# The next gate and skip matrix multiplied into the down weights of the first mixture

**Profile.** The page is one execution under the profiler, slowest core; times in us unless marked ns, Lnnn a source line. Parts: engine busy times, 40 slices in busy tenths (PEclk is TensorE's granted clock), DMA queues, the critical chain, the costliest instruction groups (busy, mean ns, idle before and its releaser), DMA issues. The chain is left out here.

```text
span 2353.5 us, 45919 instructions
## 1 busy us (share of the span) xinstructions
PE 2149.0 (91%) x13061; PEld 1805.9 (77%) x13062; DVE 1142.2 (49%) x2902; ACT 743.8 (32%) x1398; POOL 613.9 (26%) x629
## 2 busy tenths in 40 slices
PE   5999999999846999999899999999999299999996
PEld 2567566756635999999899998999899288898885
DVE  0344344434443565555655555565555446454553
ACT  1221332122113343433434333343333134332331
POOL 0030442144340223322332223322332212111111
PEclk7997999799967999999999999999999699999998
DMA  8866777676632121211212111121112123232311
GB/s 241 246 173 172 205 209 187 184 211 203 171 83 68 46 72 39 69 60 45 72 40 69 52 63 55 57 71 36 50 39 74 52 76 101 90 106 80 94 46 46
DMA packets 170897, 238.41 MB, mean 101 GB/s; under 512 B 21099, under 2 KB 141632, under 8 KB 170479
## 3 DMA queue, kind: packets, MB, share of 16 engines
q1 hardware_dynamic: 119471, 166.73, 24.8%
q0 software_dynamic: 29760, 50.81, 6.8%
q10 hardware_dynamic: 21632, 20.45, 3.1%
HBM read 137.75 MB, written 126.64 MB: 112 GB/s over the span
## 5 line engine op out<-in xcount | busy, mean ns | idle before, releaser
L1333 PE MATMUL mix_p_o<-mix_w_hi,mix_h_hi 128*128 128x256 f32 x1855 | 538.6, 290 | 14.2 <-DVE mix_rows L1264 6.6
L1333 PE MATMUL mix_p_o<-mix_w_lo,mix_h_hi 128*128 128x256 f32 x1832 | 518.0, 283 | 0.0
L1333 PE MATMUL mix_p_o<-mix_w_hi,mix_h_lo 128*128 128x256 f32 x1832 | 516.4, 282 | 0.0
L1051 POOL DMA_INDIRECT out<-mix_rows,mix_out_idx x252 | 251.2, 997 | 455.5 <-DVE mix_rows L1264 382.3
L1333 PEld LDWEIGHTS mix_p_o<-mix_w_hi,mix_h_hi 128*128 128x128 f32 x1855 | 350.6, 189 | 21.2 <-DVE mix_rows L1264 7.8
L1047 POOL DMA_INDIRECT region<-mix_rows,mix_next_idx x168 | 165.2, 983 | 761.1 <-DVE mix_rows L1262 716.1
L1333 PEld LDWEIGHTS mix_p_o<-mix_w_hi,mix_h_lo 128*128 128x128 f32 x1832 | 346.4, 189 | 2.5
L1333 PEld LDWEIGHTS mix_p_o<-mix_w_lo,mix_h_hi 128*128 128x128 f32 x1832 | 345.4, 189 | 0.0
L444 POOL DMA_INDIRECT region<-rows,idx x192 | 192.2, 1001 | 508.8 <-issue 508.8
L1108 ACT ACTIVATE mix_h_hi<-mix_p_h 128x512 fp32r<-128x512 f32 x252 | 150.6, 598 | 318.4 <-PE mix_p_h L1312 316.6
L1222 DVE SCALAR_TENSOR_TENSOR mix_h_lo<-mix_p_t,mix_h_hi 128x512 fp32r<-128x512 f32 x252 | 170.3, 689 | 125.0 <-ACT mix_h_hi L1108 120.6
(11 more groups left out here) (174 smaller groups left out, 3161.4 us busy)
## 6 DMA issues: line engine op xcount, KB each, us to landing
mix_xin<-region SPq DMA_DIRECT2D x65, 520.0 KB, 3.8
stage<-w SPq DMA_DIRECT2D x32, 1024.0 KB, 5.4
stage<-x_t SPq DMA_DIRECT2D x48, 416.0 KB
a_dram<-a_out SPq DMA_DIRECT2D x48, 416.0 KB
c_dram<-c_out ACTq DMA_DIRECT2D x104, 192.0 KB, 2.1
rows<-c_dram SPq DMA_DIRECT2D x48, 416.0 KB
b_in<-a_dram SPq DMA_DIRECT2D x16, 768.0 KB, 9.3
region<-zero_rows SPq DMA_DIRECT2D x16, 520.0 KB, 3.3
```

Source lines behind the costliest of these rows:

```text
L1051: pool.indirect_dma_start(out=out, out_offset=bass.IndirectOffsetOnAxis(ap=out_idx[:, par, n:n + 1], axis=0), in_=rows[:, par, n, 0:D], in ...
L1333: mm = nc.tensor.matmul(p_o[n % 2][:, 0:D], h[:, f, tok], w[:, at], start=(f == 0 and i == 0), stop=(f == chunks - 1 and i == len(products ...
```

**Timings so far.**

| what | value |
|---|---|
| median of three runs | 2357.84 us |
| the profiled execution | 2355.31 us, span 2353.5 us |
| TensorE (PE) busy | 2149.0 us, 91% of the span |
| VectorE (DVE) busy | 1142.2 us, 49% |
| ScalarE (ACT) busy | 743.8 us, 32% |
| GpSimd (POOL) busy | 613.9 us, 26% |
| mean granted TensorE clock | 0.935 |
| loads of 520 KB of rows (mix_xin<-region), issue to landing | 3.8 us |
| loads of 1024 KB of weights (stage<-w), issue to landing | 5.4 us |

**Task.**

```python
Y = np.fft.rfft(x, axis=1) * F;  y = np.fft.irfft(Y, n=2496, axis=1)      # filter

# mixture 1: every token goes to the expert of its largest logit
logits = x @ w_gate;  e = argmax(logits);  g = softmax(logits)[e]
x = g * (np.maximum(x @ w1[e], 0) @ w2[e])        # w1[e] 256x1024, w2[e] 1024x256

# mixture 2: the same, for tokens with x @ w_skip > 0; the others are copied
logits2 = x @ w_gate2;  do = (x @ w_skip) > 0
out = x;  out[do] = x[do] + g2 * (np.maximum(x[do] @ w12[e2], 0) @ w22[e2])
```

**Modification.** The product of the down weights with the gate and skip weights (1024 x 9 for every expert, padded to 10 columns) is computed once, at the end of the filter: the transposed down weights are loaded in 16 halves of 512 KB, TensorE multiplies each in 8 fp32 products, and ScalarE copies the result into `ahead`. In the first mixture these 10 columns stand in front of the 256 down weights of each chunk, so that one `down` product of 266 columns gives the logits and the results. `res`, its transposition, the copy back and the products for the logits are gone. The choice of experts moves from chunk 5 to chunk 1 of the next tile, the weights of the gate from behind the last chunk to chunk 4.

```diff
+            def load_turned(i):                       # filter stage, SyncE
+                if i >= 2:
+                    sp.wait_ge(ahead_done, i - 1)
+                e, h = i // 2, i % 2
+                src = w2_t[e, :, h * (F // 2):(h + 1) * (F // 2)].rearrange("(c p) f -> p c f", c=2)
+                sp.dma_start(turned[:, h], src).then_inc(turned_in[h], 16)
...
             sp.wait_ge(a_done, GP * B)
+            for i in range(2):
+                load_turned(i)
             load_weights(sp, k, w1, w2, 0, k["first_raw"][0])
             move(None, B - 1)
+            for i in range(2, 2 * E):
+                load_turned(i)
...
+            def copy_ahead(i):                        # filter stage, ScalarE
+                act.wait_ge(ahead_done, i + 1)
+                e, h = i // 2, i % 2
+                fs = slice(h * NF // 2, (h + 1) * NF // 2)
+                nc.scalar.activation(k["ahead"][:, e, fs], p_ahead[h], ACT.Copy).then_inc(ahead_copied, 1)
...
+            def look_ahead(i):                        # filter stage, TensorE
+                e, h = i // 2, i % 2
+                pe.wait_ge(turned_in[h], 16 * e + 16)
+                if i >= 2:
+                    pe.wait_ge(ahead_copied, i - 1)
+                for f in range(NF // 2):
+                    for c in range(2):
+                        mm = nc.tensor.matmul(p_ahead[h][:, f], turned[:, h, c, f * 128:f * 128 + 128], wg2[:, c],
+                                              start=(c == 0), stop=(c == 1))
+                mm.then_inc(ahead_done, 1)
             stage_bc(B - 1, B - 2)
+            pe.wait_ge(wg2_in, 48)
+            pe.wait_ge(b_filtered, UP * B)
+            for i in range(2):
+                look_ahead(i)
+            pe.wait_ge(ahead_copied, 2)
             stage_d(B - 1, B * GP, last=True)
             ranks(*HALVES[1])
+            pe.wait_ge(t_copied, GP * B)
+            for i in range(2, E):
+                look_ahead(i)
             turn_table(pe, nc, k, table_buf, p_table, tiles_known, table_turned)
+            for i in range(E, 2 * E):
+                look_ahead(i)
...
+    DX = D + L if first else D                        # mixture stage
+    Y = DX - D
...
                 if opening:                           # hidden, ScalarE
                     act.wait_ge(down_in, 16 * kord + 16)
                     if past(s, 1):
                         act.wait_ge(o_done, NB * s)
+                    if first:
+                        e = field(act, table, s, EXPERT, E - 1)
+                        nc.scalar.activation(down_hi_w[:, :, 0:Y], k["ahead"][:, bass.ds(e, 1)].rearrange(
+                            "p o f l -> p (o f) l"), ACT.Copy)
...
-                    if before is not None and f == 0:
-                        copy_gt(before, NB - 2)
-                    if before is not None and f == 2:
-                        copy_gt(before, NB - 1)
-                    if before is not None and f == 6:
+                    if before is not None and f == 3:
                         exp(before)
...
+                if opening and first:                 # hidden, VectorE
+                    e = field(dve, table, s, EXPERT, E - 1)
+                    dve.wait_ge(down_hi, NF * kord + 1)
+                    nc.vector.tensor_tensor(down_lo_w[:, :, 0:Y], k["ahead"][:, bass.ds(e, 1)].rearrange(
+                        "p o f l -> p (o f) l"), down_hi_w[:, :, 0:Y].bitcast(F32), ALU.subtract)
...
-                    if before is not None and f == 5:
-                        choose_next(before)
+                    if before is not None and f == 1:
+                        choose_next(before, (s + 1) & 1)
+                    if before is not None and f == 4:
+                        weigh_next(before, (s + 1) & 1)
...
-                if before is not None:
-                    weigh_next(before, (s + 1) & 1)
...
-                        mm = nc.tensor.matmul(p_o[n % 2][:, 0:D], h[:, f, tok], w[:, at],
+                        mm = nc.tensor.matmul(p_o[n % 2][:, 0:DX], h[:, f, tok], w[:, f],
                                               start=(f == 0 and i == 0),
                                               stop=(f == chunks - 1 and i == len(products) - 1))
...
-            def transpose_res(s, n):
-                pe.wait_ge(res_copied, NB * s + n + 1)
-                if past(s, 1) or n >= 1:
-                    pe.wait_ge(gt_copied, NB * s + n)
-                for c in range(2):
-                    mm = nc.tensor.transpose(p_g[:, n % 2, c], res[:, n, c * 128:(c + 1) * 128], k["ident"][:])
-                mm.then_inc(gt_done, 1)
-
-            def gate_logits(s, n):
-                pe.wait_ge(gt_copied, NB * s + n + 1)
-                if n == 0 and past(s, 1):
-                    pe.wait_ge(placed, s)
-                for c in range(2):
-                    mm = nc.tensor.matmul(logits[:, n], res_t[:, n % 2, c], wg[:, c], start=(c == 0), stop=(c == 1))
-                mm.then_inc(logits_done, 1)
```

More of the change, by code:

```diff
@@ L48 @@
 W1, WALL = 2 * F, 2 * F + NF * D
+L = E + 2
 CAP = -(-TOK // T) * T + T
@@ L318, in filter_stage @@
         table_buf = table_buffers(nc, ctx, 0)
+        turned = k["stage"][:, WALL:WALL + 2 * F].rearrange("p (h c f) -> p h c f", h=2, c=2)
+        wg2 = sb("wg2", [128, 2, L])
         pad_ps = [ps(f"p_ad{i}", [PA, 2 * D]) for i in range(2)]
@@ L328, in filter_stage @@
         consts_in, ma_in = sem("consts_in"), sem("ma_in")
+        wg2_in, turned_in = sem("wg2_in"), [sem(f"turned_in{h}") for h in range(2)]
+        ahead_done, ahead_copied = sem("ahead_done"), sem("ahead_copied")
+        p_ahead = [x[:, 0:NF // 2 * L].rearrange("p (f l) -> p f l", l=L) for x in p_b]
         tables_in = [sem(f"tables_in{i}") for i in range(len(U_CHUNKS))]
@@ L417, in _ @@
             load_x(1)
+            sp.wait_ge(set_up, 5)
+            sp.dma_start(wg2[:, :, 0:E], w_gate2.rearrange("(c p) e -> p c e", c=2)).then_inc(wg2_in, 16)
+            for c in range(2):
+                sp.dma_start(wg2[:, c, E:E + 1], w_skip2[c * 128:(c + 1) * 128]).then_inc(wg2_in, 16)
             move(1, 0)
@@ L509, in _ @@
                 copy_t(b)
+            def copy_ahead(i):
[3 more added lines that the diff above has]
+                nc.scalar.activation(k["ahead"][:, e, fs], p_ahead[h], ACT.Copy).then_inc(ahead_copied, 1)
             copy_c(B - 1, B - 2)
+            for i in range(2):
+                copy_ahead(i)
             copy_t(B - 1, last=True)
             exp(*HALVES[1])
+            for i in range(2, 2 * E):
+                copy_ahead(i)
         @block.vector
@@ L897, in mixture_stage @@
         w_raw = k["stage"][:, 0:WALL]
-        w_hi, w_lo = sb("w_hi", [128, WALL], F32R), sb("w_lo", [128, WALL], F32R)
+        w_hi, w_lo = sb("w_hi", [128, W1 + NF * DX], F32R), sb("w_lo", [128, W1 + NF * DX], F32R)
+        down_raw = w_raw[:, W1:].rearrange("p (f n) -> p f n", n=D)
+        down_hi_w, down_lo_w = (x[:, W1:].rearrange("p (f n) -> p f n", n=DX) for x in (w_hi, w_lo))
         xin = sb("xin", [128, NB, ROW])
-        kept = sb("kept", [128, NB, ROW])
+        K0 = D if first else 0
+        kept = sb("kept", [128, NB, ROW - K0])
         x_hi, x_lo = sb("x_hi", [128, 2, T], F32R), sb("x_lo", [128, 2, T], F32R)
         h_hi, h_lo = sb("h_hi", [128, NF, T], F32R), sb("h_lo", [128, NF, T], F32R)
-        rows = sb("rows", [128, 2, NB, ROW])
+        rows = sb("rows", [128, 2, NB, Y + ROW])
         out_idx = sb("out_idx", [128, 2, NB], I32)
         if first:
-            res = sb("res", [128, NB, D])
-            res_t = sb("res_t", [128, 2, 2, 128])
-            wg = sb("wg", [128, 2, L])
             mx, best, total, slot, comp, no_comp, where = (
@@ L921, in mixture_stage @@
         if first:
-            p_g = ps("p_g", [128, 2, 2, 128])
             p_s = ps("p_s", [128, 512])
-            logits = p_s[:, 0:NB * L].rearrange("p (n l) -> p n l", l=L)
             ranks = p_s[:, 64:64 + 2 * NB * E].rearrange("p (a n e) -> p a n e", a=2, e=E)
         reloaded = sem("reloaded")
-        up_in, down_in, wg_in = sem("up_in"), sem("down_in"), sem("wg_in")
+        up_in, down_in = sem("up_in"), sem("down_in")
         up_hi, up_split, down_hi, down_split = sem("up_hi"), sem("up_split"), sem("down_hi"), sem("down_split")
@@ L1048, in scatter @@
                             out=region[1], out_offset=bass.IndirectOffsetOnAxis(ap=next_idx[:, par, n:n + 1], axis=0),
-                            in_=rows[:, par, n], in_offset=None, bounds_check=REGION - 1, oob_is_err=False,
+                            in_=rows[:, par, n, Y:], in_offset=None, bounds_check=REGION - 1, oob_is_err=False,
                         ).then_inc(scattered, 16)
@@ L1052, in scatter @@
                         out=out, out_offset=bass.IndirectOffsetOnAxis(ap=out_idx[:, par, n:n + 1], axis=0),
-                        in_=rows[:, par, n, 0:D], in_offset=None, bounds_check=TOK - 1, oob_is_err=False,
```

(62 more changed lines are left out.)

48 lines of the change are left out of this document (21 added, 27 removed).

**Estimate beforehand.** The prediction took TensorE to bound the first mixture. Its terms summed as 2358 - 104 + 18 + 5 + 10 - 4 = 2283 us, and it forecast 2281 us, between 2262 and 2306.

**After the run.** The changed kernel takes 2270.09 us, the median of four runs (2262.21 to 2272.53); the kernel before took 2355.78 us beside it (2326.71 to 2362.17). The profiled execution after has a span of 2266.9 us, 86.6 us less than the 2353.5 us of before.

A forecast was written before the change was run, and what follows sets the result against it.

The forecast's parts named there:

- TensorE's stream bounds the first mixture: First mixture: TensorE is busy 393.06 of 400 us, so what leaves its stream there leaves the time.
- The removal: First mixture: a block's transposition and logits cost about 0.62 us of TensorE's stream, 2.5 us a tile, 104 us over 42 tiles.
- The ten columns: First mixture's down products: ten more columns cost 4.5 ns each product, 18 us for at most 96 products in 42 tiles.
- The loss in opening tiles: Opening tiles: VectorE's splitting, choosing and weighing stall TensorE by 1 to 1.5 us in eight of them, 10 us added.
- The filter's end: Before the first tile: eight of sixteen halves, 23 us, nearly fill TensorE's idle 29.92 us; 5 us added.
- The end of the mixture: After the last tile: its transpositions and logits, which ran one after the other, give back 4 us.
- The strongest rival of the prediction: Down products of 266 columns lose their pace, taking 0.24 us: about 480 us added, about 2745 us; chance of slower 0.03.

**Why the prediction was right, and where it was not.**

The main cause: in the first mixture TensorE works almost without a pause (busy for 393 of 400 us before), and the change takes 2.5 us of fp32 transpositions and products of 9 columns out of its stream in each of 42 tiles and adds 0.4 us of columns. With this work put back as dead work into the changed kernel, and nothing else, a full tile took 26.73 us instead of 24.20 us, and the stage grew from 1060.2 to 1154.9 us. With ScalarE's copies of the results and the waits on them put back instead, the tile stayed at 24.20 us and the stage took 1060.8 us.

The kernel with the dead work still has the ten columns, so that its stage comes out at the 1155.0 us of the kernel before is in part chance: its full tiles are 0.3 us longer than before the change, and its three places with a partly empty tile 9.1 us shorter.

The prediction's steps:

- That TensorE's stream bounds the first mixture, and that ScalarE's relief is worth nothing: right for the full tiles, by the two runs above.
- The removal at 2.5 us a tile, 104 us: right in size for a full tile, where putting the work back cost 2.53 us. Over the stage it brought back 94.7 us, since tiles that are partly empty or open an expert took less of it. The price was found by distances between starts; the mean durations of these records, 238 ns (products of 9 columns) and 285 ns (transpositions), overlap and would have misled.
- The ten columns at 4.5 ns a product, at most 18 us: right. With twenty columns instead of ten a product took 4.0 ns more, a tile 0.38 us, and the stage 13.3 us.
- The loss in opening tiles (the first of an expert, whose weights VectorE splits), 10 us: missed. No new loss came. The four distances between marks that hold such a tile alone fell from 26.9 us to between 24.4 and 24.8 us, 2.1 to 2.5 us each, as the full ones did; they are 0.2 to 0.6 us longer than a full tile now and were 0.5 us longer before. TensorE was busy for all 24.55 us of one of them, and VectorE for 17.46 us. By the code, TensorE's four banks for hidden values and the first `down` block leave VectorE chunks of lead, which the prediction did not count.
- The filter's end, 5 us: the mechanism (new products in TensorE's idle time, which they overfill) was right and the size was off. From TensorE's last products for the ranks, ahead of the table, to the first tile it took 47.05 us and takes 61.1 us, 14 us more. The prediction priced the eight halves behind the table at 2.9 us each, 23 us, and put nothing on the six ahead of it. The eight took 29.8 us, since a half takes 3.58 us at the granted clock of 0.50 and waits up to 0.5 us for its load there. The six ahead of the table took 23.4 us where TensorE had been idle for 15.8 us, and the table came 7.4 us later after the ranks (24.22 us against 16.87 us). Put into the kernel before by themselves, the new products lengthened the 47.05 us by 9.0 us, the new loads by 2.6 us, and both by 15.7 us.
- The end of the mixture, 4 us back: missed, it is 0.4 us. From the end of the last `down` product to the second mixture's first tile it was 44.9 us and is 44.5 us. The choice of experts came 1.2 us sooner after the last product, and the first rows came 0.9 us later after the table.

The forecast of 2281 us is 2 us under the prediction's own sum, 2283 us, for no stated reason. The measured 2270.09 us is close to both in part by luck, as the misses cancel: for the first mixture and its end the terms make 80 us less, and the stage lost 94.7 us; for the filter's end they make 5 us more, and it was 14 us from the ranks on, of which 9.6 us showed in the start of the first tile, because what lay ahead of the ranks was 4.4 us shorter in that execution.

The stage's 94.7 us are made up of 71.4 us in 32 full tiles (2.23 us each), 9.3 us in the four distances with an opening tile, 14.1 us in the five distances that hold a partly empty tile, and nearly nothing at its two ends (1.1 us lost in the first tile, 1.0 us gained behind the last mark). The five would make 10.8 us at the measured price of 2.15 us a tile (2.53 less 0.38). What gave the rest there was not isolated: before the change the logit products waited 3.3 and 2.5 us for VectorE's places in two of them, but the changed kernel has other waits of about the same length there.

The strongest rival of the prediction, a product of 266 columns at twice the distance, did not come: 0.1235 us against 0.12 us.

**What to carry to other kernels.**

Where one engine is busy without a pause, price a change by the distances between starts of its instructions in a dense stretch, and not by their durations; a small product costs far more than its columns (four records of 9 columns took 0.36 us of the stream here, and the next product of 512 columns 0.32 us instead of 0.23), and a few columns more on a product that runs anyway cost only their columns (4.0 ns for ten). When the change takes work from several engines at once, put back the work of each alone as dead work: that tells whose it was. Work that moves into an idle stretch is not free if it stands in a queue ahead of something on the path, so compare its length at the clock granted there with the idle time, and count it from a fixed event near it.

**What the runs showed of the hardware.**

TensorE's clock stayed at its lower level through 48 us that were filled with products of 10 columns. This is the windows view of the kernel before with the sixteen groups of new products at the filter's end and no loads but the first two, over six groups and then the last eight:

```profile
675.00:695.00 20.00, 20.00 (x96) 20.00 (x96) 13.41 (x73) 1.02 (x5) 15.43 (x16) 0.50 0.32 87
695.00:723.00 28.00, 28.00 (x132) 27.87 (x132) 0.20 (x1) 1.63 (x8) 7.29 (x8) 0.50 0.11 32
```

The engine was busy for all of 48 us and the granted clock stayed at 0.50, the level of 1.2 GHz. It had fallen before, around a wait of 0.80 us for rows: a group of 8 records with 8 columns took 0.82 us at 650.80 and 1.43 us at 654.59. In the changed kernel the first 32 records of 10 columns directly followed the dense products of the filter and took 3.64 us, at a granted clock of 1.00 (2.4 GHz); later 32 of them took 7.0 us. In the kernel of the view above the same first 32 took 4.97 us, at a mean granted clock of 0.70 (626.88 to 631.85). The clock rose again only in the first mixture: in the changed kernel the distances of the up products of 512 columns fell from 0.43 to 0.23 us at 743.4 us. The Trainium skill, page "TensorE: Matmul & The Clock Gate", section "What's actually happening", says that the hardware sets the clock by how busy the engine has been; in the view above a row that is busy throughout did not raise it, and the measurement decides.

The noise of this kernel lies mostly in the filter. Its first 620 us had different mean clocks, as the windows view of the two extremes shows, first the changed kernel with TensorE's dead work, then the one with ScalarE's copies:

```profile
0.00:620.00 620.00, 562.92 (x2694) 367.87 (x2695) 246.83 (x501) 165.60 (x297) 169.41 (x182) 0.95 0.76 212
```

```profile
0.00:620.00 620.00, 569.67 (x2539) 370.94 (x2541) 229.94 (x464) 158.71 (x283) 149.58 (x162) 0.89 0.74 203
```

They have the same filter, and their first tiles start at 705.95 and 749.25 us. Why the clock differed was not looked into. The first mixture as it was before the change took 1155.0, 1155.2, 1154.5 and 1153.3 us in four traces, of the kernel before and of the three kernels that add to its filter. So effects of ten microseconds that drown in the whole time are plain in a stage that is measured between two marks.
